# Vector masks ahead of the gated product, two filling pieces ahead of the inverse: an attention and mixture-of-experts kernel

### Which function is being tuned?

```python
def _attn_ref(q, k, v, beta):
    k_n = k / (np.linalg.norm(k, axis=-1, keepdims=True) + 1e-06)
    for t in range(S):
        kt, vt, bt = (k_n[:, :, t], v[:, :, t], beta[:, :, t, None])
        y[:, :, t] = np.einsum('bhd,bhde->bhe', q[:, :, t], state)
        v_old = np.einsum('bhde,bhd->bhe', state, kt)
        state = state + bt[:, :, :, None] * np.einsum('bhd,bhe->bhde', kt, vt - v_old)

def _moe_ref(x, w_gate, w_val, w_out):          # 3072 tokens
    gate = 1.0 / (1.0 + np.exp(-(x @ w_gate)))
    val = x @ w_val
    return (gate * val @ w_out)

def _moe2_ref(x, expert_emb, tau, w1, w2):      # 8 experts
    xn = x / (np.linalg.norm(x, axis=-1, keepdims=True) + 1e-06)
    en = expert_emb / (np.linalg.norm(expert_emb, axis=-1, keepdims=True) + 1e-06)
    logits = xn @ en.T / tau
    expert_idx = np.argmax(logits, axis=1)
    probs = softmax(logits); gate_w = probs[np.arange(N), expert_idx]
    for e in range(E):
        mask = expert_idx == e
        out[mask] = gate_w[mask, None] * (np.maximum(x[mask] @ w1[e], 0.0) @ w2[e])
```

### What does the change do?

On DVE the mask of levels 3 and 6 comes ahead of the gated product that stood before it; the key norm is taken in one or two pieces at other places between two masks; `choose` and the gate chains move a little; `gate_d` and `place` (the last operations of the routing of a pair of groups) run at the start of the next step. The norm of the expert embedding no longer stands ahead of the first group but is spread over its masks, and the products with the output weights run later. On PE the first half of the first inverse comes after `fill(1)` instead of after `fill(0)`. ScalarE writes three of the six preset tiles that GpSimd wrote, and takes the first sigmoid of a step ahead of the copy of the inverse. GpSimd scatters after the inverse's low part.

```diff
 pool:
-        for l in range(1, LEVELS):
+        for l in range(1, 4):
             pool.tensor_copy(MP[l][:, :, :], mI...).then_inc(const_ok, 1)
-            if l == 3:
-                keys(1)
+        keys(1)
...
             if s > LAG:
                 g_low(n - 1)
+            if g is not None:
+                inverse_low(g, 0)
+                inverse_low(g, 1)
+            if moe:
+                g_low(n)
             if s > LAG and routed(s - 1) is not None:
                 scatter_ids(routed(s - 1))
             if s > LAG and settled(s - 1) is not None:
                 scatter_gates(settled(s - 1))
-            if g is not None:
-                inverse_low(g, 0)
-                inverse_low(g, 1)
-            if moe:
-                g_low(n)
 dve:
         norm_c(1)
-        expert_norm()
...
             if moe:
                 gated(n)
+            if settled(s - 1) is not None:
+                gate_d(settled(s - 1))
+            if routed(s - 1) is not None:
+                place(routed(s - 1))
             if routed(s) is not None:
                 rows_out(routed(s))
             if g is not None:
                 level_mask(g, 1)
+            if s == 0:
+                expert_norm_a()
             if moe:
                 gated(n + 1)
+            if nxt is not None and moe:
+                norm_a(nxt)
+            if g is not None:
+                level_mask(g, 2)
+            if s == 0:
+                expert_norm_b()
+            if nxt is not None and moe:
+                norm_b(nxt)
+                norm_c(nxt)
+            if nxt is not None and 0 < s < PRE:
+                norm_a(nxt)
+            if g is not None:
+                level_mask(g, 3)
+            if s == 0:
+                expert_norm_c()
+            if nxt is not None and 0 < s < PRE:
+                norm_b(nxt)
+            if moe:
+                gated(n + 2)
+            if cg is not None and cg < NG - B:
+                state_update(cg)
+            if g is not None:
+                level_mask(g, 4)
             if s == 0:
                 expert_transposed()
-            if nxt is not None and s >= PRE:
-                norm_a(nxt)
-            if g is not None:
-                level_mask(g, 2)
-            if moe:
-                gated(n + 2)
-            if nxt is not None and s >= PRE:
-                norm_b(nxt)
             if nxt is not None and 0 < s < PRE:
-                norm_a(nxt)
-            if g is not None:
-                level_mask(g, 3)
-            if nxt is not None and s >= PRE:
                 norm_c(nxt)
-            if nxt is not None and 0 < s < PRE:
-                norm_b(nxt)
+            if moe:
+                gated(n + 3)
+            if routed(s) is not None:
+                choose(routed(s))
             if settled(s) is not None:
                 gate_a(settled(s))
-            if routed(s) is not None:
-                choose(routed(s))
...
                 gate_b(settled(s))
             if g is not None:
                 level_mask(g, 5)
...
+            if g is not None:
+                level_mask(g, 6)
             if moe:
                 gated(n + 4)
-            if g is not None:
-                level_mask(g, 6)
...
-            if settled(s) is not None:
-                gate_d(settled(s))
-            if routed(s) is not None:
-                place(routed(s))
 act:
+        act.wait_ge(const_in, CONST_IN)
+        for l in range(4, LEVELS):
+            nc.scalar.copy(MP[l][:, :, :], mI...).then_inc(preset_ok, 1)
         act.wait_ge(emb_in, EMB_IN)
...
+            if moe:
+                sigmoid(n)
             if g is not None:
                 first_inverse(g, 0)
-            if moe:
-                sigmoid(n)
-            if g is not None:
                 first_inverse(g, 1)
 pe:
             def fill(i):
                 if s < LAG:
                     if s == 0 and i == 0:
+                        warm(9)
+                    if s == 0 and i == 9:
                         expert_transposes()
-                    if s == 0 and 5 <= i < 5 + 3 * KT:
-                        expert_products(i - 5)
+                    if 11 <= 18 * s + i < 11 + 3 * KT:
+                        expert_products(18 * s + i - 11)
                     else:
                         warm(3)
-                    if s == 0 and i == 16:
+                    if s == 1 and i == 5:
                         expert_weights()
...
             fill(0)
+            fill(1)
             if g is not None:
                 first_inverse(g, 0)
-            fill(1)
             fill(2)
```

More of the change, by code:

```diff
@@ L47 @@
 EMB_IN = 16 * 4
-CONST_OK = 5 + 3 + LEVELS - 1
 EYE_OK = 5 + 2
@@ L187, in build @@
     lg_ok = sem("lg_ok")
+    preset_ok = sem("preset_ok")
     wet_ps = sem("wet_ps")
@@ L430, in body @@
                 g_low(n - 1)
[L431 to L434, removed]
             if g is not None:
@@ L439, in body @@
                 g_low(n)
+            if s > LAG and routed(s - 1) is not None:
+                scatter_ids(routed(s - 1))
+            if s > LAG and settled(s - 1) is not None:
+                scatter_gates(settled(s - 1))
+            if moe:
                 g_low(n + 1)
@@ L543, in norm_c, with expert_norm_a @@
             nc.vector.reciprocal(rn[:, :], quo[:, :]).then_inc(rn_ok, 1)
-        def expert_norm():
+        def expert_norm_a():
             dve.wait_ge(emb_in, EMB_IN)
@@ L549, in expert_norm, with expert_norm_b, expert_norm_c @@
             root_step(esc[:, 0:1], esc[:, 1:2], esc[:, 2:3], esc[:, 3:4])
+        def expert_norm_b():
             root_step(esc[:, 0:1], esc[:, 1:2], esc[:, 2:3], esc[:, 3:4])
             link(nc.vector.tensor_scalar(esc[:, 2:3], esc[:, 1:2], 1e-6, None, ALU.add))
+        def expert_norm_c():
             link(nc.vector.reciprocal(esc[:, 4:5], esc[:, 2:3]))
@@ L597, in level_mask @@
             if g == 0:
-                dve.wait_ge(const_ok, CONST_OK - (LEVELS - 1) + l)
+                dve.wait_ge(*((const_ok, EYE_OK + 1 + l) if l <= 3 else (preset_ok, l - 3)))
             wait(dve, m_ps, (LEVELS - 1) * g + l)
@@ L702, in body @@
                 gram_masks(g, 1)
+            if s == 1:
+                expert_product(2)
             if moe:
                 gated(n)
+            if settled(s - 1) is not None:
+                gate_d(settled(s - 1))
+            if routed(s - 1) is not None:
+                place(routed(s - 1))
             if routed(s) is not None:
@@ L708, in body @@
                 level_mask(g, 1)
+            if s == 0:
+                expert_norm_a()
             if moe:
                 gated(n + 1)
-            if s == 0:
-                expert_transposed()
-            if nxt is not None and s >= PRE:
+            if nxt is not None and moe:
                 norm_a(nxt)
@@ L724, in body @@
                 level_mask(g, 3)
-            if nxt is not None and s >= PRE:
-                norm_c(nxt)
+            if s == 0:
+                expert_norm_c()
             if nxt is not None and 0 < s < PRE:
                 norm_b(nxt)
-            if settled(s) is not None:
-                gate_a(settled(s))
-            if routed(s) is not None:
-                choose(routed(s))
+            if moe:
+                gated(n + 2)
             if cg is not None and cg < NG - B:
@@ L736, in body @@
                 level_mask(g, 4)
+            if s == 0:
+                expert_transposed()
             if nxt is not None and 0 < s < PRE:
                 norm_c(nxt)
-            if s == 0:
-                expert_product(0)
             if moe:
                 gated(n + 3)
+            if routed(s) is not None:
+                choose(routed(s))
             if settled(s) is not None:
+                gate_a(settled(s))
                 gate_b(settled(s))
@@ L746, in body @@
                 level_mask(g, 5)
-            if s == 0:
-                expert_product(1)
             if cg is not None:
@@ L752, in body @@
                 gate_c(settled(s))
+            if g is not None:
+                level_mask(g, 6)
             if moe:
                 gated(n + 4)
+            if s == 0:
+                expert_product(0)
             if g is not None:
-                level_mask(g, 6)
-                if s == 0:
-                    expert_product(2)
                 residual(g, 0)
@@ L762, in body @@
                 rank(routed(s))
-            if moe:
-                gated(n + 5)
             if g is not None:
@@ L767, in body @@
                 inverse_out(g, 1)
-            if settled(s) is not None:
-                gate_d(settled(s))
-            if routed(s) is not None:
-                place(routed(s))
+            if s == 0:
+                expert_product(1)
+            if moe:
+                gated(n + 5)
         for s in range(NS):
             body(s)
-            if s == 0:
+            if s == 1:
                 expert_weights()
@@ L781, in _ @@
         last = NM - 1
```

(7 more changed lines are left out.)

### Where does the old version spend its time?

One profiled execution on the slowest core, in us unless ns is written; L12 is line 12 of the kernel. 1 busy time (PEld: TensorE's weight loads), 2 busy tenths in 40 slices (PEclk: granted clock), 3 DMA queues, 4 the chain that ended last, 5 costly groups with the idle time before them and its releaser, 6 DMA issues.

```text
span 1358.0 us, 28014 instructions
## 1 busy us (share of the span) xinstructions
PE 1289.0 (95%) x11289; PEld 1040.3 (77%) x11289; DVE 614.3 (45%) x1470; ACT 415.6 (31%) x934; POOL 477.2 (35%) x527
## 2 busy tenths in 40 slices
PE   5989999999999999999999999999799999999998
PEld 2668898888988889888898988999645555555554
DVE  5565556665556565656556665533411111111111
ACT  1453333333433333333433333332111111111110
POOL 6564324333334333433333433323232222222221
PEclk7999999999999999999999999999989999999999
DMA  4331000100000000100001000006083133311010
GB/s 143 100 112 42 13 30 14 30 19 19 25 19 31 19 25 13 31 19 19 25 18 30 19 25 13 19 1 198 18 201 115 60 123 125 127 31 33 28 35 1
DMA packets 44702, 66.89 MB, mean 49 GB/s; under 512 B 8122, under 2 KB 36962, under 8 KB 44577
## 3 DMA queue, kind: packets, MB, share of 16 engines
q1 hardware_dynamic: 37088, 54.19, 13.2%
q0 software_dynamic: 7488, 10.91, 2.8%
HBM read 55.29 MB, written 11.16 MB: 49 GB/s over the span
## 4 chain that ended last, share of the span: by engine, by line
PE 80%; DVE 12%; issue 2%; ACT 2%; DMA 1%; POOL 1%; SPq 1%; POOLq 0%; DVEq 0%
PE ps L1143 21%; PE ps L1327 12%; PE ps L1337 11%; PE ps L1155 8%; PE ps L1105 3%; PE ps L1077 3%; PE ps L1113 3%; DVE MP L600 3%; DVE BA L589 2%; PE ps L1080 2%; PE ps L1111 2%; PE ps L1052 2%; PE ps L1346 2%; PE ps L1069 2%; PE ps L1036 2%
## 5 line engine op out<-in xcount | busy, mean ns | idle before, releaser
L1143 PE MATMUL ps<-xh,wgh 128*128 128x256 f32 x864 | 265.9, 308 | 0.0
L1143 PE MATMUL ps<-xl,wgh 128*128 128x256 f32 x864 | 243.6, 282 | 0.0
L1143 PE MATMUL ps<-xh,wgl 128*128 128x256 f32 x864 | 243.1, 281 | 0.0
L389 POOL TENSOR_TENSOR gl<-sg,gh 128x256 fp32r<-128x256 f32 x144 | 105.8, 735 | 347.3 <-ACT gh L888 345.7
L1327 PE MATMUL ps<-W,xsT 128*128 x372 | 170.6, 609 | 1.8 <-SPq L338 0.9
L1143 PEld LDWEIGHTS ps<-xh,wgh 128*128 128x128 f32 x864 | 164.1, 190 | 7.9 <-issue 7.0
L1337 PE MATMUL ps<-W,hT 128*128 x496 | 165.2, 487 | 0.9 <-ACT hT L1004 0.9
L1143 PEld LDWEIGHTS ps<-xl,wgh 128*128 128x128 f32 x864 | 164.7, 191 | 0.0
L1143 PEld LDWEIGHTS ps<-xh,wgl 128*128 128x128 f32 x864 | 163.9, 190 | 0.0
L628 DVE TENSOR_TENSOR sg<-sg,ps 128x256 f32<-128x256 f32 x144 | 60.5, 420 | 219.5 <-ACT sg L884 217.9
L1337 PEld LDWEIGHTS ps<-W,hT 128*128 128x128 f32 x496 | 94.2, 190 | 73.0 <-issue 15.7
(11 more groups left out here) (187 smaller groups left out, 2300.2 us busy)
## 6 DMA issues: line engine op xcount, KB each, us to landing
W<-w_dram SPq DMA_DIRECT2D x16, 1536.0 KB, 11.3
kin<-kv_dram SPq DMA_DIRECT2D x24, 192.0 KB, 2.3
kqT<-qT_dram SPq DMA_DIRECT2D x48, 96.0 KB, 2.5
vin<-kv_dram SPq DMA_DIRECT2D x24, 192.0 KB
x_dram<-x2r SPq DMA_DIRECT2D x24, 192.0 KB
woT<-woT_dram SPq DMA_DIRECT2D x1, 2304.0 KB, 8.2
stage<-w_gate_dram SPq DMA_DIRECT2D x6, 384.0 KB, 3.9
stage<-w_val_dram SPq DMA_DIRECT2D x6, 384.0 KB, 3.1
```

The lines of the kernel that those rows point to most:

```text
L389: pool.tensor_tensor(gl[n % 2][:, :], gp[n % 2][:, :], gh[n % 2][:, :].bitcast(F32), ALU.subtract).then_inc(gl_ok, 1)
L1143: mm = pe.matmul(ps[n % 2][:, kind * TB:(kind + 1) * TB], w[:, kind, a, cs], v[m % 2][:, a, :], start=(a == 0 and x == 0), stop=(a == KT - ...
```

### How fast was the old version?

| | value |
|---|---|
| median of 3 runs | 1367.54 us (1367.33 to 1367.67) |
| the profiled execution | 1359.69 us, its span 1358.0 us |
| PE busy | 1289.0 us, 95% |
| DVE busy | 614.3 us, 45% |
| ACT (ScalarE) busy | 415.6 us, 31% |
| POOL (GpSimd) busy | 477.2 us, 35% |
| granted PE clock, mean | 0.991 |
| chain of waits: share of PE, DVE | 80%, 12% |

### Faster or slower?

The kernel now needs 2.6% less time.

| | before | changed |
|---|---|---|
| median | 1367.43 us (4 runs, 1367.09 to 1367.67) | 1331.84 us (4 runs, 1330.87 to 1333.90) |
| ratio | | 0.9742 (95% interval 0.9727 to 0.9756) |
| profiled execution | 1359.69 us | 1333.90 us |
| PE busy | 1289.0 us, 95% | 1287.6 us, 97% |

A forecast was written before the change was run, and what follows sets the result against it. PE was taken to bound the kernel from step 3 to step 23, idling only where DVE is late. Terms: 22 + 3 - 2 = 23 us less, giving 1344.5 us, 8 times in 10 between 1338 and 1353.

The forecast's parts named there:

- The direction and the mechanism: Level 3 and first inverse: mask going first ends before PE's filling piece; a filling piece over 1 us covers the inverse's operand.
- Together about 22 us: Steps 3 to 23: gain from removing PE's waits for level masks (16.4 of 18.0 us) and the first inverse's operand.
- 2 us for new waits: Cost of `gate_d` and row copies ahead of the first mask every second step, and `choose` or gate chain crowding mask 5.
- The start: 3 us forecast: Embedding norm ahead of the first gram mask: 5.0 us return, counted as 3 us because weights' loading also gates step 3.
- The other side: Mask 1 waits over 1 us in 21 steps, projections stall as much, start gives nothing: near 1372 us; slower, chance 0.03.

### Why the kernel got faster, and why by more than forecast

**Main cause.** The masks of levels 3 and 6 now stand ahead of VectorE's gated product and the key norm stands between two masks. With that part alone the kernel ran at 0.9762 of the time before (0.9749 to 0.9774), 32.6 us faster; the whole change had 0.9742 in one session and 0.9777 in another. From step 3 on TensorE's list is full, so every delay of a mask is a delay of the end: steps 3 to 22 fell from 755.2 to 726.9 us with the whole change, and to 726.8 us with that part alone.

**The direction and the mechanism were right.** The forecast said that mask 3 was late behind a gated product and three norm operations, and that a filling piece would cover the mask once it went first. In the trace after, the mask starts 0.45 us after the start of TensorE's masked product and the wait is gone. It also said that a filling piece ahead of the first inverse covers that operand; alone, that move gave 9.4 us (0.9933, 0.9919 to 0.9947).

**The step that failed first: "Together about 22 us".** The sum took the idle time that the waits report as the whole cost. By the starts of TensorE's batches, a reported wait of 0.77 us delayed the list by 0.92 us. At the first inverse, delays of 0.64 us in one kind of step and 0.67 us in the other were reported as 0.50 and 0.15 us. At level 6 a delay of 0.29 us was not reported at all, since the matmul ahead of it is drawn longer (0.34 us) than the spacing at which matmuls really follow (0.18 us), and the 0.14 us that are left is too short a gap to be listed. A delay of 0.48 us at the mask of level 4, in every second step and reported as 0.32 us, was left out of the sum: the operations that choose the expert had stood ahead of that mask, stretched by GpSimd, and now come behind it. Moving only the mask of level 6 confirmed it: 0.9948 (0.9935 to 0.9961), 7.1 us, where the waits promised nothing. Counted in this way the removed delays are 4.21 us per pair of steps, about 40 us in steps 3 to 22, where the forecast had 22.

**The term that failed second: 2 us for new waits.** The two places were named rightly, mask 1 behind the moved end of the gate with the row copies, and mask 5 behind the gate's chain. They cost 0.57 and 0.80 us per pair of steps, from steps 6 and 7 on, about 12 us up to step 22. The forecast had priced the small VectorE operations at the time that they take undisturbed: some 2 us with the row copies, where they took 3.2 us. One of them, on 2 columns, took 0.17 us at the end of the step and 0.99 us in its new place, until GpSimd's operation ended. The Trainium skill describes this in the section "SBUF: two separate sides" of the page "SBUF — State Buffer": VectorE and GpSimd share a port pair as an exclusive lock for a whole instruction, which a VectorE operation needs in a two-port mode or with two inputs in SBUF. The traces agree. In the steady part of the 14 profiles all 639 short VectorE operations (2 to 16 columns; `tensor_scalar`, `tensor_tensor`, `scalar_tensor_tensor`, casts) that began 5 ns or more behind a GpSimd `tensor_tensor` that had at least 0.3 us to run ended 0.01 to 0.04 us behind it. The 126 that began at most 3 ns behind it or up to 13 ns ahead were not held, nor was any of 135 reductions and 81 reciprocals.

**The start: 3 us forecast, about 1 measured.** The first gram mask came 4.5 us earlier (17.18 instead of 21.67 us), but with the start's part alone the kernel ran at 0.9991 (0.9980 to 1.0002). The embedding's operations that had stood ahead now stand among the first group's masks and in step 1, and give most of it back; the forecast's 3 us already allowed for part of that, but not enough.

**The base, and chance.** The timed runs of the kernel before were 7.7 us longer than the profiled one (1367.4 against 1359.7 us), and the forecast took its terms from the luckier execution. Steps account for 28.3 of the 35.6 us. A second profile of the kernel before, 4.9 us longer in its span, shows part of the rest: in three steps the operations that choose the expert met GpSimd and were held, 0.74 us each. The other part need not belong to the change at all: timed again, both kernels side by side, the gain was 30.8 us, and the part behind the start of step 23 took 491.6 to 498.5 us from profile to profile. How the rest of the 7 us divides was not settled.

**The other side.** The forecast's worst case, put near 1372 us, does not follow from its own terms: over 1 us in each of 21 steps at the first mask and as much again at the projections, less 22 us gained, come to some 1388 us. In the changed kernel the first mask cost 0.57 us in every second step, and no projection stalled in the steady part.

**What the change left.** Its two parts without the moved routing and the start reach 0.9694 (0.9681 to 0.9707). With the routing placed in real gaps, the gate's norm and its end behind the third gated product and GpSimd's scatter last in the step, the kernel takes 1319.66 us, 0.9660 (0.9646 to 0.9674), and TensorE is busy 749.37 of 750 us of the steady part. Steps 3 to 22 take 715.0 us there, 11.9 less than in the changed kernel.

### What carries over to other kernels?

Where an engine with a full list waits for another, price the wait by the starts of its batches in two places that should be alike, not by the reported idle time: here 0.77 us was worth 0.92, and a wait worth 0.29 us was not reported. Put the operation that the full engine waits for first and the one with slack behind it. Before a chain of tiny VectorE operations is moved, look at what GpSimd does in that stretch, since each with two inputs or a `tensor_scalar` may be held until GpSimd's operation ends; and where timed runs are longer than the profiled one, take a second profile before doing the sum. Before a ratio from one session is set against one from another, time one kernel in both: here the same two kernels gave 0.9742 and 0.9777.

### What was not expected of the hardware?

- A VectorE operation on 128x2 elements took 0.17 or 0.99 us, one on 128x16 0.18 or 1.18 us, by whether GpSimd was at work beside it. The start decides by nanoseconds: the same operation took 0.18 us when it began 1 ns behind GpSimd's and 0.76 us when it began 5 ns behind it. Reductions and reciprocals were never held.
- Moving a GpSimd scatter of two tiny DMAs further back in its list, with nothing else changed, was worth some 10 us (ratios 0.9736 and 0.9660; steps 3 to 22 725.1 and 715.0 us), as neither it nor the scaled keys behind it met VectorE's chain any more.
- The same changed kernel had a median of 1331.84 us in one session and 1335.81 us in another; step lengths agreed to 0.02 us in most steps from 3 on, and 4.8 us of difference lay behind the start of step 23.
